# A matmul of ones ahead of each unit's score matmuls, in an agent attention followed by two routed expert networks

**Profiler page.** How to read it: one execution, slowest core, us unless ns; L and a number is a source line. 1 busy time by engine, 2 the same in 40 slices (tenths; PEclk the granted TensorE clock), 3 DMA queues, 4 the chain that set the end, 5 groups by cost and what they waited for, 6 DMA issues and landing times.

```text
span 1705.8 us, 36575 instructions
## 1 busy us (share of the span) xinstructions
PE 1553.9 (91%) x8056; PEld 962.8 (56%) x8057; DVE 1096.5 (64%) x4578; ACT 948.2 (56%) x2624; POOL 584.1 (34%) x653
## 2 busy tenths in 40 slices
PE   7996799999949999999999999959999999999995
PEld 6895589999925444454444555424444444444442
DVE  1555458888867777787787677645555555555553
ACT  2443346666636666666666566525555555555553
POOL 1001126666652333333333322313333332332332
PEclk6558855555559999999999999979999999999998
DMA  3446723233231122121221111121111111111111
GB/s 106 144 151 174 214 86 97 86 95 90 69 99 41 54 62 62 50 71 53 58 62 37 50 38 37 49 80 33 48 49 37 50 47 36 50 48 39 50 44 34
DMA packets 76378, 118.54 MB, mean 69 GB/s; under 512 B 13999, under 2 KB 37785, under 8 KB 76329
## 3 DMA queue, kind: packets, MB, share of 16 engines
q1 hardware_dynamic: 52649, 63.22, 13.6%
q0 software_dynamic: 22528, 52.65, 9.7%
q10 hardware_dynamic: 1152, 2.13, 0.3%
HBM read 77.59 MB, written 41.54 MB: 70 GB/s over the span
## 4 chain that ended last, share of the span: by engine, by line
PE 42%; DMA 17%; DVE 14%; issue 13%; ACT 6%; DVEq 3%; SPq 3%; POOL 1%; ACTq 0%; POOLq 0%
DMA arena<-sorted 14%; PE ps L1214 8%; PE ps L1300 5%; PE ps L1209 5%; PE ps L1322 4%; ACT arena L669 3%; PE ps L1344 3%; PE ps L1342 3%; PE ps L1343 3%; PE ps L1352 3%; PE ps L1354 3%; PE ps L1353 3%; DVE arena L1124 3%; SPq L394 3%; DVEq L1059 2%
## 5 line engine op out<-in xcount | busy, mean ns | idle before, releaser
L1124 DVE SCALAR_TENSOR_TENSOR arena<-ps,arena 128x512 f16<-128x512 f32 x736 | 497.0, 688 | 330.2 <-ACT arena L669 326.5
L669 ACT ACTIVATE arena<-ps 128x512 f16<-128x512 f32 x736 | 441.8, 600 | 404.5 <-PE ps L1344 395.4
L487 POOL DMA_INDIRECT sorted<-arena,posi x368 | 358.9, 975 | 512.8 <-DVE posi L908 359.4
L487 POOL DMA_INDIRECT out<-arena,posi x188 | 182.6, 971 | 382.2 <-ACT arena L659 322.7
L1352 PE MATMUL ps<-arena,W 128*128 128x512 f16 x736 | 279.4, 380 | 13.6 <-DVE arena L1124 11.2
L1342 PE MATMUL ps<-arena,W 128*128 128x512 f16 x736 | 280.6, 381 | 7.4 <-issue 4.4
L1343 PE MATMUL ps<-arena,W 128*128 128x512 f16 x736 | 280.6, 381 | 0.0
L1344 PE MATMUL ps<-arena,W 128*128 128x512 f16 x736 | 280.4, 381 | 0.0
L1354 PE MATMUL ps<-arena,W 128*128 128x512 f16 x736 | 279.4, 380 | 0.0
L1353 PE MATMUL ps<-arena,W 128*128 128x512 f16 x736 | 279.4, 380 | 0.0
L1214 PEld LDWEIGHTS ps<-agT,kT 128*128 128x128 f32 x720 | 164.6, 333 | 5.6 <-ACT kT L554 4.8
(11 more groups left out here) (196 smaller groups left out, 2141.1 us busy)
## 6 DMA issues: line engine op xcount, KB each, us to landing
arena<-sorted SPq DMA_DIRECT2D x96, 260.0 KB, 2.7
wst<-in_moe_w POOLq DMA_DIRECT2D x32, 512.0 KB, 4.5
kring<-in_k SPq DMA_DIRECT2D x44, 256.0 KB, 2.7
vring<-in_v SPq DMA_DIRECT2D x44, 256.0 KB, 3.4
kring<-in_q SPq DMA_DIRECT2D x44, 256.0 KB
sorted<-arena,posi POOLq DMA_INDIRECT x368
out<-arena,posi POOLq DMA_INDIRECT x188, 2.3
sorted<-padrow SPq DMA_DIRECT2D x9, 260.0 KB, 3.4
```

Of the source, the lines that this page charges most:

```text
L487: pool.indirect_dma_start(target, bass.IndirectOffsetOnAxis(ap=posi[0:n, slot, c:c + 1], axis=0), rows[slot][0:n, c, 0:width], None, bound ...
L669: act.activation(hh[c], ps[:, c % 4, :], ACT.Relu).then_inc(f.hhi, 1)
L1124: STT(hl[c], ps[:, c % 4, :], 0.0, hh[c], ALU.max, ALU.subtract).then_inc(f.hlo, 1)
```

**Starting point.**

| | before |
|---|---|
| time, median of 3 runs | 1713.36 us (1711.47 to 1716.39) |
| span of the profiled execution | 1705.8 us, 36575 instructions |
| TensorE busy | 1553.9 us (91%) |
| VectorE busy | 1096.5 us (64%) |
| ScalarE busy | 948.2 us (56%) |
| GpSimd busy | 584.1 us (34%) |
| mean granted TensorE clock | 0.861 |

**Task.**

```python
def _attn_ref(q, k, v, agents):
    a2k = sm(agents, k)            # softmax of scale * agents @ k^T, over the tokens
    agent_v = a2k @ v
    q2a = sm(q, agents)            # softmax over the 49 agents
    return q2a @ agent_v

def reference(...):
    x = attention(...).reshape(B * N, 128)
    x = moe(x, cosine router, w1, w2)      # top-1 expert, relu between w1 and w2
    return moe2(x, linear router, w1, w2)  # top-1 expert again
```

**Modification.** In `scores`, which the key stage (banks 2 and 3) and the query stage (bank 1) call for each unit, one bf16 matmul is issued first, of the 128 x 128 tile of ones against the same tile repeated to 512 columns. It writes the whole bank into which the unit's score matmuls then write, each of them with a start of its own. The waits ahead of `scores` are those of before. The value stage does not call `scores`.

```diff
             def scores(u, bank, done):
+                mm(ps[:, bank, :], ones[:, :], ones[:, :].unsqueeze(1).to_broadcast([P, 4, P]), start=True, stop=True)
                 for c in range(u.nt):
                     last = mm(ps[:, bank, c * A:(c + 1) * A], kT[:, u.slot2, c * P:(c + 1) * P], agT[:, u.b, :],
                               start=True, stop=True)
```

**Estimate beforehand.** The prediction took TensorE at half clock to bound the key and query stages. At an unchanged clock, 92 added matmuls made 1713 + 38 = about 1751 us, range 1665 to 1762.

**Effect.** Slower: a run takes 1.6% more time than it did.

| | before | after |
|---|---|---|
| time, median | 1714.26 us (4 runs, 1711.47 to 1716.39) | 1742.53 us (4 runs, 1732.12 to 1750.03) |
| ratio of the times | | 1.0162, 95% interval 1.0124 to 1.0200 |
| span of the profiled execution | 1705.8 us | 1742.9 us (its time was 1744.55 us) |
| TensorE busy | 1553.9 us | 1586.8 us |
| mean granted clock | 0.861 | 0.858 |

The account below looks back on a forecast made before the run.

Parts of the forecast that it names:

- That TensorE bounds both stages, with nothing to hide in: Key and query stages: TensorE busy 40.00 of 40 us at clock 0.50, so added work adds to the end.
- The price of one matmul, 0.36 to 0.44 us: Key and query units: one added 512-column matmul takes 0.36 to 0.44 us at clock 0.50; 92 make 33 to 40 us.
- Weights mostly overlapped: Added matmul in key and query units: its weight load is mostly overlapped; no separate time was given.
- The sum, 38 us: Whole kernel at an unchanged clock: 1713 + 38 = about 1751 us.
- That the ones would not lift the clock for good: Key and query stages: one more matmul of 0.4 us in 2.9 or 6.2 us slightly more likely too little; slower 0.54.
- same: Whole kernel: the outcome of neither faster nor slower, given a chance of 0.04.
- The other side, a clock lifted for the whole of a stage: Ones lift the clock: query stage 32 us less, key stage 33 us less, about 1648 us; faster 0.42.

**Why the prediction was right.**

The main cause of the measured outcome is the streaming time of the added matmul on TensorE, which bounds the attention's key and query stages at half clock. A key unit went from 2.45 to 2.88 us and a query unit from 5.73 to 6.15 us, each by the 0.43 us that the matmul of ones takes in the chain, with TensorE busy 40.00 of 40 us at clock 0.50 before and after. Over 92 units that is 39 us; the kernel became 28 us slower (1742.53 for 1714.26 us).

- **That TensorE bounds both stages, with nothing to hide in:** right but for 2 us. The unit grew by the whole of the matmul, and ScalarE and VectorE merely did less per microsecond; only the key stage's first units hid some of it, where TensorE's idle time fell from 4.3 to 2.1 us. With the matmul in the query stage alone the kernel took 1731.18 us, 18 us more than before, of the 20 that 46 matmuls make.
- **The price of one matmul, 0.36 to 0.44 us:** right, 0.43. The Trainium skill, page "TensorE: Matmul & The Clock Gate", section "Wait — 56ns, not 53.3ns?", states 426.7 ns from start to start for 512 columns at 1.2 GHz; this case's trace agrees, with 0.43 us in the chain.
- **Weights mostly overlapped:** right for 512 columns. With 128 columns it fails: the unit grew by 0.21 us instead of 0.11, and the kernel took 1729.49 us; by the timeline the next fp32 weights were not there in time.
- **The sum, 38 us:** too large by 10. The term that was mis-sized is the clock, taken as either unchanged or lifted for the stage. What happens is a third case: spells of some 10 to 24 us at 2.4 GHz, in some runs. One in the query stage of the profiled run cut the three unit times around it from some 16.3 us (those of before plus 0.43 each) to 12.7 (365.63 to 378.29 us). With the ones in the key stage alone, one spell of 24 us took 16.7 us off the stage, and that run took 1713.42 us, the time of before; the run with the lowest clock took 1731.47. The four runs of the change go from 1750.03 us at a mean clock of 0.856, which is 36 us over before, to 1732.12 us at 0.868. Only one of these four has a profile, so for the other three the spells are inferred from the clock.
- **That the ones would not lift the clock for good:** right, but a guess. The one row behind it was that the query stage's own 2.12 us of row matmuls in each unit had not lifted the clock; the prediction said "slightly more likely", with 0.54 for slower against 0.42 for faster; its range is 97 us wide. The change measured 1.6%: if "same" is anything within 2%, that is the outcome to which it gave 0.04.
- **The other side, a clock lifted for the whole of a stage:** it did not happen. With two matmuls of ones in each unit TensorE was still at 0.50 in steady units of the key and query stages, and the kernel took 1750.91 us. The nearest to it is one spell of that kernel, which began two thirds into the key stage and lasted 41 us, to its end. The Trainium skill, page "TensorE: Matmul & The Clock Gate", section "What's actually happening", has the clock follow how busy TensorE has been. The trace does not agree in so simple a form: 40.00 us busy of 40 stayed at 0.50.

What the rises hang on is not settled. In three kernels that differ in where the ones stand, the key stage's rise came within 3 us of the unit with half as many score matmuls; leaving the ones out in just that unit did not stop it (1728.03 us, spell in the profile). But with the ones in the key stage alone a rise came there, and in the change's profile, with the same TensorE instructions within 0.02 us of the same time, it did not. Giving that unit the full number of scores left no spell in the key stage of the one profile taken and no mean clock over 0.860 (1747.61 us), which is weak evidence, since the change's profile has none there either. The value stage lifts the clock by itself in every kernel here. Why a run does or does not get a spell was not shown.

**What to carry to other kernels.**

On an engine that was busy all of the time, each added matmul cost at least the time in which its columns stream (0.43 us for 512, and 0.21 instead of 0.11 for 128), so a matmul meant to raise the clock has to be shown to raise it in the steady units, by the granted clock of the windows, before it is paid for in every unit. A few of them can be worth more than many: with 4 instead of 92 of them the median was 1706.55 us, a ratio of 0.9965 to before, with half of the runs near the time of before and half 10 to 14 us under it, at a higher mean clock. When the runs of a changed kernel spread more than those before, put their times beside their mean clocks before reading anything from one profile.

**What the runs showed of the hardware that was not expected.**

- A TensorE that is busy 40.00 of 40 us with fp32 transposes and fp32 matmuls of 49 columns stayed at 1.2 GHz. With one 512-column bf16 matmul in each key unit of 2.88 us it was again busy 40.00 of 40 us and stayed there, and so it did with two in each unit of 3.31 us for 32.00 of 32 us, until a spell began.
- Whether the clock rises is not decided by TensorE's work alone: in two kernels whose key stages give it the same instructions, with the short unit's scores at 85.28 and 85.30 us, it rose in one profile and not in the other.
- Once up, the clock held in the key stage with units of 1.5 us for 24 us. Each of the six spells seen in key and query stages ended within 1.3 us after TensorE had waited 0.58 to 1.40 us for ScalarE's copy, waits that the steady units do not have at the lower clock. Other waits, up to 1.06 us, were outlasted, so the wait is the likely end of a spell and not the shown one.
- A bf16 matmul of 128 columns in front of fp32 ones cost 0.21 us here: 0.11 us for itself and 0.11 us by which the fp32 scores behind it took longer, 1.68 for 1.57 us.
